# Who splits the first pair's inputs, what TensorE does while it waits, and when layer 1's weights are split

### What does this kernel compute?

```python
q_pool = q.reshape(4, 8, 576, 2, 64).mean(axis=3)
scores = 1/8 * q_pool @ k.transpose(0, 1, 3, 2)      # 4 x 8 x 576 x 1152
attn = softmax(scores)                                # sum guarded by 1e-9
x = (attn @ v).transpose(0, 2, 1, 3).reshape(2304, 512)
h = x @ w_in;  x = (h * cos(h)) @ w_out               # layer 0: 512 -> 2048 -> 512
h = x @ w_in2; out = elu(h) @ w_out2                  # layer 1, same sizes
```

### What was edited?

Three things change. For pair 0 alone, VectorE instead of GpSimd makes the sum of q and the low parts of k and q; GpSimd still makes the high parts. TensorE transposes the identity into `score_ps`, where nothing has been written yet: 40 pairs of transposes in slot 0 of p = -1, 12 pairs in slot 3, and 24 pairs after the last input's transposes. Layer 1's weights are split in layer 1's first block: `w_in` two slots ahead of its use (its first two slices in the last two slots of layer 0), `w_out` in the slot with its own number; the loads are reordered to match.

```diff
-                    if p:
-                        wait_filled(pool, ("q", p - 1, 3, 2))
-                    else:
-                        pool.wait_ge(zeros_made, 2)
+                    wait_filled(pool, ("q", p - 1, 3, 2))
                     nc.gpsimd.tensor_tensor(q_sum[:, :, :, :], q_raw[:, :, :, 0, :], q_raw[:, :, :, 1, :], ALU.add)\
...
                     nc.gpsimd.tensor_scalar(hi[:, p % 2, cols], full[:, cols], 1.0, 1.0, ALU.mult, ALU.mult)\
                         .then_inc(hi_made, 1)
+                    if p == 0:
+                        return
+                    if prep_number(e) == len(PREP):
+                        pool.wait_ge(split_made, len(PREP))
...
+                def keep_busy(count):
+                    for _ in range(count):
+                        for half in range(2):
+                            turn(score_ps[:, half * 4 * BANK:half * 4 * BANK + HALF], ident, half)
...
+                    if p < 0:
+                        keep_busy({0: 40, 3: 12}.get(i, 0))
...
+                    if (p, i) == (-1, MIX):
+                        keep_busy(24)
...
+                def first_sum():
+                    dve.wait_ge(q_loaded, 64)
+                    dve.wait_ge(zeros_made, 2)
+                    nc.vector.tensor_tensor(q_sum[:, :, :, :], q_raw[:, :, :, 0, :], q_raw[:, :, :, 1, :], ALU.add)\
+                        .then_inc(q_sum_made, 1)
+
+                def first_low(e):
+                    full, hi, lo = (k_full, k_hi, k_lo) if e[0] == "k" else (q_full, q_hi, q_lo)
+                    cols = prep_cols(e)
+                    dve.wait_ge(hi_made, prep_number(e) + 1)
+                    nc.vector.tensor_tensor(lo[:, 0, cols], full[:, cols], hi[:, 0, cols].bitcast(f32),
+                                            ALU.subtract).then_inc(split_made, 1)
...
+                    if p < 0:
+                        for e in entries(p, i):
+                            first_low(e)
+                        if i == 0:
+                            first_sum()
...
+            AHEAD = 2
...
                 at = j if (layer, t) == (0, NBLK - 1) else j + FT if (layer, t) == (1, 0) else -1
-                due = [(FT + at - 1, "in")] if 1 <= at <= FT else []
-                return due + ([(FT + at - FLAG - 1, "out")] if FLAG + 1 <= at <= FT + FLAG else [])
+                due = [(at + AHEAD, "in")] if FT <= at + AHEAD < 2 * FT else []
+                return due + ([(at, "out")] if FT <= at < 2 * FT else [])
...
-                for j in range(FT + FLAG):
+                for j in range(FT + 1):
                     if j < FT:
                         load_w(sp, FT + j, "in")
-                    if j >= FLAG:
-                        load_w(sp, FT + j - FLAG, "out")
+                    if j:
+                        load_w(sp, FT + j - 1, "out")
```

More of the change, by code:

```diff
@@ L370, in slot @@
                             normalise(n, hd)
-                    if i == (0 if p < 0 else 1) and exists(p + 1):
+                    if p >= 0 and i == 1 and exists(p + 1):
                         sum_q(p + 1)
```

### What did one profiled run look like?

The page is one execution under the profiler, slowest core; times in us unless marked ns, Lnnn a source line. Parts: engine busy times, 40 slices in busy tenths (PEclk is TensorE's granted clock), DMA queues, the critical chain, the costliest instruction groups (busy, mean ns, idle before and its releaser), DMA issues.

```text
span 1301.6 us, 25695 instructions
## 1 busy us (share of the span) xinstructions
PE 1247.7 (96%) x9808; PEld 1098.7 (84%) x9808; DVE 847.0 (65%) x1615; ACT 631.8 (49%) x1185; POOL 518.6 (40%) x582
## 2 busy tenths in 40 slices
PE   5899999999999979999999999999999999999998
PEld 4777777777777759999999999988999999999997
DVE  2788888888888858877777777896343434343432
ACT  3776767777777635544434444555232323232322
POOL 5676777777777436411111111674111111111110
PEclk9999999999999999999999999999999999999999
DMA  3323222422222113100000000331000000000000
GB/s 91 81 68 107 56 57 59 122 73 58 57 56 56 53 33 98 49 1 1 0 0 0 0 0 0 92 111 41 1 26 1 24 0 24 0 14 10 6 19 25
DMA packets 85915, 51.07 MB, mean 39 GB/s; under 512 B 40512, under 2 KB 75328, under 8 KB 85824
## 3 DMA queue, kind: packets, MB, share of 16 engines
q1 hardware_dynamic: 85824, 49.82, 14.3%
HBM read 45.09 MB, written 4.72 MB: 38 GB/s over the span
## 4 chain that ended last, share of the span: by engine, by line
PE 51%; DVE 7%; POOL 2%; issue 1%; ACT 1%; POOLq 0%; ACTq 0%; DVEq 0%
PE y_ps L871 26%; PE h_ps L848 25%; DVE act_out L1035 3%; POOL arg L825 1%; DVE act_out L1042 1%; DVE act_out L1028 1%; DVE act_out L1050 1%; DVE arg L1017 1%; POOL w_in_late_lo L810 1%; POOL w_out_late_lo L810 0%; ACT act_out L938 0%; ACT g_hi L955 0%; ACT x_hi L992 0%; ACT w_in_late_hi L982 0%; ACT act_out L941 0%
## 5 line engine op out<-in xcount | busy, mean ns | idle before, releaser
L611 DVE TENSOR_SCALAR_CACHE_REDUCE probs<-score_ps 128x1152 f32<-128x1152 f32 x144 | 190.4, 1356 | 52.6 <-PE score_ps L406 52.4
L955 ACT ACTIVATE g_hi<-act_out 128x384 fp32r<-128x384 f32 x192 | 100.9, 525 | 244.3 <-DVE act_out L1050 203.4
L348 POOL TENSOR_SCALAR probs<-probs,exp_inv 128x1152 f32<-128x1152 f32 x144 | 175.6, 1232 | 106.5 <-DVE exp_inv L603 105.9
L1022 DVE TENSOR_SCALAR arg<-h_ps 128x384 f32<-128x384 f32 x96 | 53.5, 558 | 235.8 <-PE h_ps L848 235.8
L848 PE MATMUL h_ps<-x_hi,w_in_late_lo 128*128 128x384 f32 x576 | 193.4, 336 | 0.0
L848 PE MATMUL h_ps<-x_hi,w_in_late_hi 128*128 128x384 f32 x576 | 193.2, 335 | 0.0
L848 PE MATMUL h_ps<-x_lo,w_in_late_hi 128*128 128x384 f32 x576 | 192.9, 335 | 0.0
L566 ACT ACTIVATE probs<-probs,neg_max 128x1152 f32<-128x1152 f32 x144 | 180.6, 1256 | 21.0 <-DVE probs L611 20.9
L825 POOL TENSOR_SCALAR act_out<-act_out 128x384 f32<-128x384 f32 x96 | 51.2, 533 | 342.5 <-ACT act_out L947 342.4
L825 POOL TENSOR_SCALAR arg<-arg 128x384 f32<-128x384 f32 x96 | 63.5, 662 | 260.9 <-DVE arg L1017 260.9
L448 PEld LDWEIGHTS ring_ps<-ident,probs 64*128 64x128 f32 x2592 | 120.5, 140 | 54.4 <-issue 28.3
(11 more groups left out here) (90 smaller groups left out, 2878.1 us busy)
## 6 DMA issues: line engine op xcount, KB each, us to landing
k_raw<-in_k_dram SPq DMA_DIRECT2D x32, 288.0 KB, 4.2
v_raw<-in_v_dram SPq DMA_DIRECT2D x32, 288.0 KB, 3.1
q_raw<-in_q_dram SPq DMA_DIRECT2D x32, 256.0 KB, 3.7
stage<-in_moe_w_in_dram SPq DMA_DIRECT2D x32, 256.0 KB, 2.7
stage<-in_moe_w_out_dram SPq DMA_DIRECT2D x32, 256.0 KB, 2.7
out_dram<-stage SPq DMA_DIRECT2D x12, 192.0 KB, 2.2
out_dram<-stage SPq DMA_DIRECT2D x12, 128.0 KB, 2.3
q_raw<-in_q_dram SPq DMA_DIRECT2D x32, 32.0 KB, 3.6
```

Of the source, the lines that this page charges most:

```text
L348: nc.gpsimd.tensor_scalar(probs[:, r, hd, :], probs[:, r, hd, :], exp_inv[:, r, hd:hd + 1], 1.0, ALU.mult, ALU.mult).then_inc(probs_made, 1)
L611: nc.vector.tensor_scalar(probs[:, r, hd, :], score_ps[:, FROM + hd * S:FROM + (hd + 1) * S], -SCORE_SCALE, None, ALU.mult, ALU.min, accum ...
L955: nc.scalar.activation(g_hi[:, j % HR, :], act_out[:, j % HR, :], ACT.Copy)\
```

### How fast was the old version?

| | before |
|---|---|
| time, median of 3 | 1303.23 us (1301.74 to 1303.45) |
| profiled execution: its time, its span | 1303.44 us, 1301.6 us |
| PE busy | 1247.7 us, 96% |
| DVE, ACT, POOL busy | 847.0, 631.8, 518.6 us |
| PE waits, `ring_ps` for k's DMA | 6.1 us, once |
| PE waits, `score_ps` for POOL `q_lo` | 4.4 us, once |
| PE waits, `y_ps` for DVE `g_lo` | 9.3 us in 9 waits, longest 3.7 |
| PE waits, `y_ps` for DVE `x_t` | 2.3 us in 2 waits |
| PE waits, `h_ps` for DVE `x_lo` | 2.2 us, once |
| granted clock, 0 to 40 us; 40 to 44; 880 to 890 | 1.00; 0.58; 0.86 |

### Did it help?

Faster: a run takes 0.56% less time than it did.

The changed kernel takes 1295.79 us (median of 5, 1294.36 to 1297.98) against 1302.43 us for the kernel before in the same runs: a ratio of 0.9944, with a 95% interval of 0.9934 to 0.9955, 6.6 us faster. The prediction was 1292.7 us, in a range of 1289.3 to 1296.5.

A forecast was written before the change was run, and what follows sets the result against it. The prediction took TensorE to bound most of the kernel, with time won where it waits: 9.5 us at layer 0's last block and 1 us at the start, 10.5 us in sum, giving 1292.7 us, range 1289.3 to 1296.5.

The forecast's parts named there:

- The prediction's main step: Layer 0's last block: VectorE, with GpSimd's splits beside it, sets the pace; taking nearly all splits out wins 9.5 us.
- That layer 1 has room: Layer 1: VectorE busy 23.08 of 60 us, GpSimd 7.57, so both can take the splits below TensorE's pace.
- The strongest way to the other side: Splits hold layer 1's first block back, moving the 10.78 us; transposes delay the first score: 1304.3 us; slower: 0.02.
- the whole 10.78 us: Layer 0's last block takes 77.65 us against 66.87 for a steady block, 10.78 us more.
- The 1.3 us left at the border: Layer border: 1.3 of the 10.78 us stay lost, for splits in the last two slots and layer 1's first x.
- The start, 1 us: Kernel start: 1 us won by VectorE's part and the added transposes together, the clock's dip at 40 us included.
- some 3 us from VectorE's part: Kernel start: low parts and the sum on VectorE bring the first score, at 15.87 us, some 3 us earlier.
- the doubt about the transposes: Kernel start: 76 pairs take up to 11.1 us in TensorE's queue, only partly in waits; outlasting the inputs gives gain back.

### Why the prediction came out right, and where its sum was too large

**What made the gain.** The kernel became 6.6 us faster (1302.43 to 1295.79 us), and the main cause is that GpSimd's splits of layer 1's weights left layer 0's last block: with that move alone the kernel took 1297.93 us against 1303.25, 0.9954 of the time before. The prediction's main step, that VectorE set that block's pace because GpSimd's splits ran beside it, was right. In that block two of VectorE's instructions took 1.59 and 0.98 us instead of 0.56 and 0.35. When GpSimd's low parts were cut to 4 of 512 elements in the kernel before, with all else kept in place, both fell back, the block went from 77.65 to 66.80 us, and the kernel took 1291.80 us.

**That layer 1 has room.** The prediction held that VectorE and GpSimd can take the splits in there below TensorE's pace. That was right in the main. In layer 1's first block GpSimd is busy for up to 8.0 of 10 us, and TensorE keeps to 4.18 us a slot from slot 4 on (counted from 0), as in a steady block. Layer 1's VectorE is busy for 38% of the time in a steady block; layer 0's is for 66%, and what it has left in a slot, 0.84 us of waiting for TensorE, is less than the 1.66 us by which the splits lengthened its work. The strongest way to the other side, that the whole 10.78 us moves on into layer 1, did not happen.

**The 1.3 us left at the border: the term that was mis-sized.** The prediction won 9.5 of the 10.78 us and put the rest of the loss on the splits in layer 0's last two slots and on the first x of layer 1. Those cost nothing: layer 1's first product came on the beat. But from the first product of layer 0's last block to that of layer 1's second the kernel still took 138.97 us, 5.2 more than two undisturbed blocks. In layer 1's slot 3 TensorE waited 3.73 us for ScalarE to copy out layer 0's last outputs, and ran nine matmuls in 3.65 us instead of 2.08 behind the wait, at a granted clock of 0.83 from 890 to 900 us. ScalarE had not been slow: it stood before the copies for 4.75 us, for a load of weights that its program puts first in that slot. Moving the splits into layer 1 moved that wait ahead of the outputs. When ScalarE copied the outputs before it made the slot's high parts, the wait was gone, the stretch kept 1.9 us over two undisturbed blocks, and the kernel took 1292.21 us, 0.9917 of the time before. What remains goes with the loop of loads, high parts and GpSimd's splits: a round of it for two slots takes 8.59 us, where TensorE needs 8.36. So the gain at the border was 6.14 us in the two traces where 9.5 had been counted.

**The start, 1 us.** The prediction counted some 3 us from VectorE's part, most of which the added transposes would take back. The profiled pair shows 0.55 us of gain at layer 0's last block, and the first score came 1.56 us earlier. Without the transposes it came 2.53 us earlier than before, close to the 3 that were counted; the sum of q, which VectorE makes behind k's first low part, ended at 10.35 us in the changed kernel instead of 9.59, and no run shows what the other order would give. The kernel without the transposes took 1294.62 us, the same as the changed one within its interval, so the doubt about the transposes was right. How much of the start's gain lasts varies: layer 0's last block began at 811.90 to 812.53 us in three profiles of kernels in which GpSimd does it all as before, and at 809.03 to 811.82 in three with VectorE's part. That spread is larger than the term.

**How narrow it was.** The measured time lies 0.7 us inside the upper end of the range. The sum started from 1303.23 us, and the kernel before took 1302.43 when it was timed beside the changed one; from 1303.23 a gain of 6.6 us would have ended at 1296.6, just outside. The mechanism was right, but that the time fell inside the range is in part luck.

**What stays open.** How much the transposes help or harm within that spread, and which part of the loop of loads and splits would have to be shortened to win the 1.9 us that remain over the border.

### What carries over to other kernels?

When work is moved to a stage with room, look at where it lands in each engine's program order, not only at the busy shares: a step that waited for a load held back what stood behind it in ScalarE's program, here for 4.75 us the outputs that TensorE was waiting for. Before waiting work is added to a slot, put first what another engine needs at once. Compare the same instruction's duration in two stages of one trace: an instruction that takes nearly three times as long beside another engine's shows a contention that shares of busy time show only as a busy engine (here 1.59 us beside a split, 0.56 without).

### What did the runs show of the hardware?

GpSimd's subtraction of 512 elements a partition stretched two of VectorE's instructions on SBUF 2.8-fold (0.56 to 1.59 us, 0.35 to 0.98), and left the one with an input in PSUM that ran beside it as it was (0.55 us).

The granted clock reads 1.00 for the first 40 us of the kernel before, but TensorE did not run at one pace there. Its weight loads of one shape, in that kernel:

```profile
23.05 0.33 PEld L406 LDWEIGHTS score_ps<-k_hi,q_hi 64*128 64x128 f32 x1
...
36.83 0.18 PEld L406 LDWEIGHTS score_ps<-k_lo,q_hi 64*128 64x128 f32 x1
```

In the changed kernel loads of that shape take 0.33 us where the granted clock reads 0.50 (21 to 22 us) and 0.18 where it reads 1.00 (33.66 us). So the lower of the two paces held at the start of the kernel before, and the rows of the clock did not show it. In the profile of the changed kernel the rows do show changes: a granted clock of 0.50 (1.2 GHz) from 12 to 17 us, 1.00 (2.4 GHz) from 18 to 20 us, and 0.50 again at 21 us after TensorE had been idle between 18 and 20.

```profile
16.00:17.00 1.00, 1.00 (x11) 0.86 (x9) 0.00 (x0) 0.00 (x0) 0.00 (x0) 0.50 0.23 88
18.00:20.00 2.00, 0.00 (x0) 0.00 (x0) 2.00 (x3) 0.87 (x2) 1.51 (x2) 1.00 0.00 0
21.00:22.00 1.00, 1.00 (x9) 1.00 (x7) 0.13 (x1) 0.84 (x2) 0.00 (x0) 0.50 0.00 0
```

The Trainium skill, TensorE: Matmul & The Clock Gate, section "Seeing it yourself", warns that clock events in a trace are not fully to be trusted; the loads of 0.33 us at a granted clock of 1.00 agree.
